# Two raw buffers for w_out2's staging, loaded a pair ahead, with its casts on ScalarE

**Profiler page.** How to read it: one execution, slowest core, us unless ns; L and a number is a source line. 1 busy time by engine, 2 the same in 40 slices (tenths; PEclk the granted TensorE clock), 3 DMA queues, 4 the chain that set the end, 5 groups by cost and what they waited for, 6 DMA issues and landing times.

```text
span 1386.8 us, 23089 instructions
## 1 busy us (share of the span) xinstructions
PE 1366.1 (99%) x8152; PEld 1120.6 (81%) x8152; DVE 1007.7 (73%) x1782; ACT 723.0 (52%) x1458; POOL 162.9 (12%) x212
## 2 busy tenths in 40 slices
PE   8999999999999999999999999999999999999999
PEld 6778787777778878888899888888888888888887
DVE  7887979797887878776567557955598457845665
ACT  4776666656656665665322334643365334733454
POOL 1131224142432422000000000000000000000000
PEclk9999999999999999999999999999999999999999
DMA  9888988897898867759879757675577557665355
GB/s 369 273 277 283 290 235 286 265 286 269 266 285 261 272 223 242 250 174 320 288 274 353 276 197 238 228 239 182 193 274 232 197 197 267 207 223 196 105 189 194
DMA packets 133456, 342.29 MB, mean 247 GB/s; under 512 B 27104, under 2 KB 63072, under 8 KB 123360
## 3 DMA queue, kind: packets, MB, share of 16 engines
q1 hardware_dynamic: 133200, 340.24, 73.0%
q10 hardware_dynamic: 144, 0.59, 0.1%
HBM read 277.87 MB, written 62.91 MB: 246 GB/s over the span
## 4 chain that ended last, share of the span: by engine, by line
PE 90%; DVE 8%; issue 1%; ACT 0%; DMA 0%; DVEq 0%; SPq 0%; ACTq 0%
PE banks L391 11%; PE banks L392 10%; PE banks L393 10%; PE banks L1096 7%; PE banks L1062 7%; PE banks L1063 7%; PE banks L1097 7%; PE banks L1095 7%; PE banks L1061 7%; PE banks L1177 4%; PE banks L1179 3%; PE banks L1178 3%; PE banks L900 2%; DVE g_ring L2125 2%; DVE m_operands L1909 1%
## 5 line engine op out<-in xcount | busy, mean ns | idle before, releaser
L391 PE MATMUL banks<-g_high,w_out_ring 128*128 128x512 f32 x640 | 257.1, 402 | 0.0
L392 PE MATMUL banks<-g_low,w_out_ring 128*128 128x512 f32 x640 | 251.2, 392 | 0.0
L393 PE MATMUL banks<-g_high,w_out_ring 128*128 128x512 f32 x640 | 249.7, 390 | 0.0
L1097 PE MATMUL banks<-g_high,w_out_ring 128*128 128x512 f32 x448 | 174.3, 389 | 0.0
L1095 PE MATMUL banks<-g_high,w_out_ring 128*128 128x512 f32 x448 | 174.3, 389 | 0.0
L1096 PE MATMUL banks<-g_low,w_out_ring 128*128 128x512 f32 x448 | 174.3, 389 | 0.0
L1061 PE MATMUL banks<-x_operands_wide,w_in_first 128*128 128x512 f32 x448 | 174.3, 389 | 0.0
L1062 PE MATMUL banks<-x_operands_wide,w_in_first 128*128 128x512 f32 x448 | 174.3, 389 | 0.0
L1063 PE MATMUL banks<-x_operands_wide,w_in_first 128*128 128x512 f32 x448 | 174.3, 389 | 0.0
L391 PEld LDWEIGHTS banks<-g_high,w_out_ring 128*128 128x128 f32 x640 | 120.0, 188 | 32.3 <-issue 16.7
L393 PEld LDWEIGHTS banks<-g_high,w_out_ring 128*128 128x128 f32 x640 | 120.3, 188 | 27.4
(11 more groups left out here) (260 smaller groups left out, 2695.2 us busy)
## 6 DMA issues: line engine op xcount, KB each, us to landing
w_out_ring<-w_out_parts_scratch SPq DMA_DIRECT2D x128, 512.0 KB, 5.3
w_out_ring<-w_out_operands_scratch SPq DMA_DIRECT2D x128, 512.0 KB, 3.9
w_in_ring<-w_in SPq DMA_DIRECT2D x32, 1024.0 KB, 7.6
w_in_first<-w_in_operands_scratch SPq DMA_DIRECT2D x30, 1024.0 KB, 5.0
w_in_first<-w_in_operands_scratch SPq DMA_DIRECT2D x30, 768.0 KB, 4.3
qT<-q_T SPq DMA_DIRECT2D x16, 576.0 KB, 8.4
x1T_scratch<-out_store SPq DMA_DIRECT2D x9, 1024.0 KB, 7.4
v_rows<-v_rows SPq DMA_DIRECT2D x8, 1024.0 KB, 7.4
```

The source lines that it names most:

```text
L391: nc.tensor.matmul(out, high, rhigh, start=first, stop=False)
L392: nc.tensor.matmul(out, high, rlow, start=False, stop=False)
L393: return nc.tensor.matmul(out, low, rhigh, start=False, stop=last)
L1097: last = nc.tensor.matmul(out, low, GH[:, ring, :], start=False, stop=kp == PF - 1, skip_group_check=True)
```

**Timings so far.**

| | before |
|---|---|
| time, median of 3 runs | 1390.59 us (1388.95 to 1390.7) |
| the profiled execution's own time | 1388.89 us |
| its span | 1386.8 us |
| TensorE matmuls busy | 1366.1 us (99%) |
| VectorE busy | 1007.7 us (73%) |
| ScalarE busy | 723.0 us (52%) |
| GpSimd busy | 162.9 us (12%) |
| granted TensorE clock | 1.00 |
| first and last start of a staged block's GpSimd work | 132.3 and 528.4 us |

**Reference program.**

```python
def _attn_ref(q, k, v, p):              # 8 batches, 8 heads, 576 tokens, head size 64, 32 packs
    p_packed = sm_attn(p, k, v)
    return sm_attn(q, p_packed, p_packed)

x = attn_out                            # 4608 x 512
h = x @ w_in1                           # 512 x 2048
x = (h - np.tanh(h)) @ w_out1           # 2048 x 512
h = x @ w_in2
out = (s * np.maximum(h, 0) ** 2 + b) @ w_out2
```

**Patch.** The raw blocks of w_out2 get a tile of their own, `W2R`, with two buffers (before, they lay in the half of `W2A` that the low parts overwrite). Block i's load is issued one pair before its own and waits for the splits of block i - 2, where before it waited for the store of block i - 1. The running sum and the low parts of the raw blocks now come ahead of the mixing on GpSimd. The three casts of a block move from GpSimd to ScalarE: the one of the raw blocks stands before the fourth tanh of the block's pair, the two of the mixed blocks before that of the next pair. The store of the raw blocks' parts now counts on the same semaphore as the other two.

```diff
--- before.py
+++ after.py
@@ -80,7 +80,7 @@
 OP_OF = {0: 0, 1: 2, 2: 6, 3: 4, 4: 7, 5: 5, 6: 3}
 G11, G21, G22, G12, GT1 = range(5)
 BLOCK_OF = {0: G11, 1: G21, 2: G11, 3: GT1, 4: G22, 5: G12, 6: G21}
-STAGED = 2 * 16
+STAGED = 3 * 16
 STAGE_AT = {p: i for i, p in enumerate((11, 13, 17, 19, 21, 25, 27, 29, 33, 35, 37, 41, 43, 45, 49, 51))}
 X_MIX_AT = {17: 0, 19: 1, 21: 2, 23: 3}
 X_HIGH_AT = {23: 0, 25: 1, 27: 2, 29: 3, 38: 4, 40: 5, 42: 6}
@@ -188,8 +188,8 @@
     AT_RAW = [at("probs2T_raw_even", [P, NPR, 2, U1], F32, G_AT + 34560),
               at("probs2T_raw_odd", [P, NPR, 2, U1], F32, G_AT)]
     GR = at("g1_ring", [P, 4, 2, S], F32, G_AT + 16128)
+    W2R = at("w_out2_raw", [P, 2, 4, P], F32, AR + 43008)
     W2A = at("w_out2_blocks", [P, 4, 2, P], F32R, G_AT + 50688)
-    W2A_RAW = at("w_out2_blocks_raw", [P, 4, 2, P], F32, G_AT + 50688)
     W2B = at("w_out2_s1_s3", [P, 2, 2, P], F32R, G_AT + 54784)
     W2B_RAW = at("w_out2_s1_s3_raw", [P, 2, 2, P], F32, G_AT + 54784)
     W2C = at("w_out2_s2_s4", [P, 2, 2, P], F32R, MB_AT + 28672)
@@ -327,9 +327,8 @@
     w_out1_out = [sem(f"w_out1_out{i}") for i in range(RING)]
     left_out = [sem(f"left_out{i}") for i in range(4)]
     left_in = [sem(f"left_in{i}") for i in range(2)]
-    w_out2_raw_in, w_out2_mixed = sem("w_out2_raw_in"), sem("w_out2_mixed")
+    w_out2_raw_in, w_out2_mixed = [sem(f"w_out2_raw_in{i}") for i in range(2)], sem("w_out2_mixed")
     w_out2_split, w_out2_out, w_out2_sum = sem("w_out2_split"), sem("w_out2_out"), sem("w_out2_sum")
-    w_out2_blocks_out = sem("w_out2_blocks_out")
     xb_in = [sem(f"x_block_in{i}") for i in range(4)]
     wc_moved = [sem(f"w_in2_moved{q}") for q in range(PF)]
     wc_first, wc_last = [sem(f"w_in2_first{i}") for i in range(2)], [sem(f"w_in2_last{i}") for i in range(2)]
@@ -485,9 +484,9 @@
                              ).then_inc(w_out1_out[i % RING], 16)
 
             def load_w_out2(i):
-                wait(sp, w_out2_blocks_out, 16 * i)
-                sp.dma_start(W2A_RAW[:, :, 1, :], w_out2[i, :, :].rearrange("p (a f) -> p a f", a=4)
-                             ).then_inc(w_out2_raw_in, 16)
+                wait(sp, w_out2_split, 3 * (i - 1))
+                sp.dma_start(W2R[:, i % 2, :, :], w_out2[i, :, :].rearrange("p (a f) -> p a f", a=4)
+                             ).then_inc(w_out2_raw_in[i % 2], 16)
 
             def staged_rows(i):
                 kp, m = divmod(i, 2)
@@ -496,7 +495,7 @@
 
             def store_w_out2_blocks(i):
                 sp.wait_ge(w_out2_split, 3 * i + 1)
-                sp.dma_start(staged_rows(i)[:, 0:4, :, :], read(W2A[:, :, :, :])).then_inc(w_out2_blocks_out, 16)
+                sp.dma_start(staged_rows(i)[:, 0:4, :, :], read(W2A[:, :, :, :])).then_inc(w_out2_out, 16)
 
             def store_w_out2_sums(i):
                 sp.wait_ge(w_out2_split, 3 * i + 2)
@@ -668,10 +667,10 @@
                         load_q(b + 2, 1)
                     if q == 7:
                         store_x(b - 1)
+                if p + 1 in STAGE_AT:
+                    load_w_out2(STAGE_AT[p + 1])
                 if p - 1 in STAGE_AT:
                     store_w_out2_blocks(STAGE_AT[p - 1])
-                if p in STAGE_AT:
-                    load_w_out2(STAGE_AT[p])
                 if b == B - 1:
                     if q == 0:
                         sp.wait_ge(packed_done, 2 * B)
@@ -680,7 +679,6 @@
                     if q == 1:
                         load_w_in2(1)
                     if q == 2:
-                        sp.wait_ge(w_out2_blocks_out, 16 * FC)
                         sp.wait_ge(w_out2_out, STAGED * FC)
                         sp.wait_ge(p4_done, NPAIRS - PF - PLAIN)
                         load_w_in2(7)
@@ -792,22 +790,10 @@
 
             pair_of = {i: p for p, i in STAGE_AT.items()}
 
-            def mix_w_out2(i):
+            def sum_w_out2(i):
                 kp, m = divmod(i, 2)
-                a11, a21, a12, a22 = (W2A_RAW[:, x, 1, :] for x in range(4))
-                s1, s3, s2, s4 = W2B_RAW[:, 0, 1, :], W2B_RAW[:, 1, 1, :], W2C_RAW[:, 0, 1, :], W2C_RAW[:, 1, 1, :]
                 total = WSUM[:, m:KX:2, :]
-                pool.wait_ge(w_out2_raw_in, 16 * (i + 1))
-                if i:
-                    pool.wait_ge(w_out2_out, STAGED * i)
-                pool.wait_ge(g_done, 4 * pair_of[i] + 4)
-                nc.gpsimd.tensor_tensor(s1, a21, a22, ALU.add).then_inc(w_out2_mixed, 1)
-                nc.gpsimd.tensor_tensor(s3, a11, a21, ALU.subtract).then_inc(w_out2_mixed, 1)
-                pool.wait_ge(w_out2_mixed, 4 * i + 1)
-                nc.gpsimd.tensor_tensor(s2, s1, a11, ALU.subtract).then_inc(w_out2_mixed, 1)
-                pool.wait_ge(w_out2_mixed, 4 * i + 3)
-                nc.gpsimd.tensor_tensor(s4, a12, s2, ALU.subtract).then_inc(w_out2_mixed, 1)
-                first, last = W2A_RAW[:, 0:2, 1, :], W2A_RAW[:, 2:4, 1, :]
+                first, last = W2R[:, i % 2, 0:2, :], W2R[:, i % 2, 2:4, :]
                 if kp == 0:
                     nc.gpsimd.tensor_tensor(total, first, last, ALU.add).then_inc(w_out2_sum, 1)
                 else:
@@ -816,24 +802,33 @@
                     pool.wait_ge(w_out2_sum, 2 * i - 1)
                     nc.gpsimd.tensor_tensor(total, total, last, ALU.add).then_inc(w_out2_sum, 1)
 
-            def high_w_out2(w, raw):
-                nc.gpsimd.tensor_copy(w[:, :, 0, :], raw[:, :, 1, :]).then_inc(w_out2_high, 1)
+            def mix_w_out2(i):
+                a11, a21, a12, a22 = (W2R[:, i % 2, x, :] for x in range(4))
+                s1, s3, s2, s4 = W2B_RAW[:, 0, 1, :], W2B_RAW[:, 1, 1, :], W2C_RAW[:, 0, 1, :], W2C_RAW[:, 1, 1, :]
+                nc.gpsimd.tensor_tensor(s1, a21, a22, ALU.add).then_inc(w_out2_mixed, 1)
+                nc.gpsimd.tensor_tensor(s3, a11, a21, ALU.subtract).then_inc(w_out2_mixed, 1)
+                pool.wait_ge(w_out2_mixed, 4 * i + 1)
+                nc.gpsimd.tensor_tensor(s2, s1, a11, ALU.subtract).then_inc(w_out2_mixed, 1)
+                pool.wait_ge(w_out2_mixed, 4 * i + 3)
+                nc.gpsimd.tensor_tensor(s4, a12, s2, ALU.subtract).then_inc(w_out2_mixed, 1)
 
             def low_w_out2(i, w, raw, part):
                 pool.wait_ge(w_out2_high, 3 * i + part + 1)
-                nc.gpsimd.tensor_tensor(w[:, :, 1, :], raw[:, :, 1, :], read(w[:, :, 0, :]), ALU.subtract
+                nc.gpsimd.tensor_tensor(w[:, :, 1, :], raw, read(w[:, :, 0, :]), ALU.subtract
                                         ).then_inc(w_out2_split, 1)
 
             for i in range(FC):
+                blocks, s13, s24 = W2R[:, i % 2, :, :], W2B_RAW[:, :, 1, :], W2C_RAW[:, :, 1, :]
+                pool.wait_ge(w_out2_raw_in[i % 2], 16 * (i // 2 + 1))
+                if i:
+                    pool.wait_ge(w_out2_out, STAGED * i)
+                pool.wait_ge(g_done, 4 * pair_of[i] + 4)
+                sum_w_out2(i)
+                low_w_out2(i, W2A, blocks, 0)
                 mix_w_out2(i)
                 pool.wait_ge(w_out2_mixed, 4 * i + 4)
-                pool.wait_ge(w_out2_sum, max(i + 1, 2 * i))
-                high_w_out2(W2A, W2A_RAW)
-                low_w_out2(i, W2A, W2A_RAW, 0)
-                high_w_out2(W2B, W2B_RAW)
-                high_w_out2(W2C, W2C_RAW)
-                low_w_out2(i, W2B, W2B_RAW, 1)
-                low_w_out2(i, W2C, W2C_RAW, 2)
+                low_w_out2(i, W2B, s13, 1)
+                low_w_out2(i, W2C, s24, 2)
 
         @block.tensor
         def _(pe):
@@ -1391,6 +1386,16 @@
                 act.wait_ge(w_ring_in[i % RING], 16 * (i // RING + 1))
                 nc.scalar.copy(WR[:, i % RING, 0, :], WR_RAW[:, i % RING, 1, :]).then_inc(w_out1_high, 1)
 
+            def high_w_out2_blocks(i):
+                act.wait_ge(w_out2_raw_in[i % 2], 16 * (i // 2 + 1))
+                wait(act, w_out2_out, STAGED * i)
+                nc.scalar.copy(W2A[:, :, 0, :], W2R[:, i % 2, :, :]).then_inc(w_out2_high, 1)
+
+            def high_w_out2_sums(i):
+                act.wait_ge(w_out2_mixed, 4 * i + 4)
+                nc.scalar.copy(W2B[:, :, 0, :], W2B_RAW[:, :, 1, :]).then_inc(w_out2_high, 1)
+                nc.scalar.copy(W2C[:, :, 0, :], W2C_RAW[:, :, 1, :]).then_inc(w_out2_high, 1)
+
             def norm1(n):
                 act.wait_ge(dve_stat, 2 * n + 2)
                 act.wait_ge(packed_done, n + 1)
@@ -1601,6 +1606,10 @@
                 if 1 <= b < B - 1 and q == 7:
                     at_high_part(b + 1, 1)
                     at_high_part(b + 1, 2)
+                if p in STAGE_AT:
+                    high_w_out2_blocks(STAGE_AT[p])
+                if p - 1 in STAGE_AT:
+                    high_w_out2_sums(STAGE_AT[p - 1])
                 tanh_pair(p, 3)
 
                 if b >= 1 and q == 1:
```

**Forecast.** TensorE was taken to bound the kernel, with about 12.7 us idle beside the staging. 1390.6 - 7.5 (idle time recovered) + 0.5 (ScalarE casts) = 1383.6 us; predicted 1383.5 us, range 1378 to 1390.5.

**Outcome.** The edit hardly moved the run time (+0.38%).

The changed kernel took 1395.1 us (median of 11 runs, 1390.75 to 1399.03) where the kernel before took 1389.99 us: a ratio of 1.0038, with a 95% interval of 1.0025 to 1.0052. It is about 5 us slower. The profiled execution of the changed kernel lies near the upper end of these runs (1399.03 us, span 1396.2 us), so its rows show the loss somewhat larger than the median does.

What follows compares the result with a forecast made beforehand.

Steps and rivals of the forecast that it cites:

- TensorE idle time recovered beside the staging: In the staging stretch: 60% of TensorE's 12.7 us idle time taken as recovered, 7.5 us off.
- the casts on ScalarE: Ahead of the fourth tanh: two stretches of casts, an estimated 0.7 us each, charged at 0.5 us in all.
- The bank that this tanh frees is wanted only in the next pair: At the fourth tanh: its freed bank is needed only one pair later, so added casts cost 0.5 us in all.
- What bounds the stage: In the staging stretch: TensorE, working 392.33 of 405 us; its 12.7 us idle is nearly all that can be won.
- the largest named part of it: In TensorE's idle time beside the staging: the weight load's wait for `add_pair`'s sum, 14.2 us over 15 times.
- How it would be won: Beside the staging: GpSimd starts some 6 us earlier, when VectorE works mostly from PSUM; 7.5 us recovered.
- The three casts taken off GpSimd: In each staged block: three casts fewer, about 2.1 us less GpSimd work, part of the 7.5 us gain.
- The way to the other side: VectorE's queue pushed, operand rounds late: 16 blocks each cost TensorE 0.4 us, nothing recovered, 1397 us; slower by over 0.2%: 0.09.

**Why the prediction was wrong.**

The forecast was 1383.5 us; the measured time was 1395.1 us, slower than the 1389.99 us before, and outside the range of 1378 to 1390.5. The forecast took 7.5 us off for TensorE idle time recovered beside the staging and added 0.5 us for the casts on ScalarE. The runs show about 12 us for the first and about 17 us for the second.

**The main cause** of the slower time is one wait on ScalarE. The change put three stores of a staged block on one semaphore, and made the new ScalarE cast of the raw block wait for all three of the block before, though its own data need only the first (the store of the raw blocks' parts; the other two store the mixed blocks). Where staged pairs lie two apart, the last of these stores, 6.2 to 7.9 us from issue to landing on the chain of work, had not landed when ScalarE came to the cast. ScalarE stood still 29.2 us over 10 blocks, with the fourth tanh of the pair behind the cast. VectorE's fourth subtraction waited for that tanh, and TensorE for the subtraction. Given the first store's own semaphore, and nothing else changed, the kernel took 1377.0 us where the kernel before took 1388.94 us beside it: the ratio went from 1.0038 to 0.9913. The wait alone, put in front of the tanh of a kernel whose ScalarE does none of the casts, cost 8.9 us (1386.15 against 1377.23). So the change is a gain of 12 us, from GpSimd's earlier start, and a loss of about 17 us, and the loss comes from one wait.

**The step that failed** is the price of what was added: "two stretches of ScalarE casts ahead of the fourth tanh, an estimated 0.7 us each", charged at 0.5 us in all. The casts were priced by their busy time, and the wait that comes with them was put at nothing; measured, this term is about 17 us. The casts are indeed cheap: with them on ScalarE and the wait cut to its own store the kernel took 1377.0 us, with them on GpSimd 1377.2. The wait in front of them was what counted. It could have been seen: the diff turns a semaphore of one store into one of three, and the stores' time to landing stands in the trace before as well (6.4 us for a store of the mixed blocks, the median of two in one stretch of 26 us). And since the change finishes the mixed blocks only behind ScalarE's casts in the next pair, the last store starts only some 4 us before ScalarE reaches the next block's cast (at 284.69 us and at 292.48 - 3.56 = 288.92 us in one place of the profile), and there it takes 7.71 us.

**"The bank that this tanh frees is wanted only in the next pair"** was also wrong. The fourth tanh also releases the fourth subtraction, and the attention's second scores wait for that one within the same pair. TensorE stood 9.3 us there over 5 places, up to 2.54 us at one. With the casts and their wait behind the tanh instead of in front of it the kernel took 1380.4 us, and this wait of TensorE was gone.

**What bounds the stage** was right: TensorE, with about 12.7 us of idle time beside the staging, nearly all that could be won. With the wait cut to its own store this idle time was 2.5 us, and the time fell by 12. But the largest named part of it was misread. It was given as 14.2 us over 15 times that the weight load waited for `add_pair`'s sum (VectorE's sum for a pair's products). Only 8.8 us of it (8 times) are the weight load's; 5.4 us (7 times) are the matmul's, and only these are part of the 12.7 us. The matmuls of the kT products waited 5.8 us for VectorE's subtractions, as much as for the sum.

**How it would be won** was right, and the size too small. 60% of the idle time (7.5 us) was taken as recovered. Without the wait the time fell by 12 us; 10 of them are TensorE's idle time in the staging stretch (12.7 to 2.5 us), and no row names the other 2. The reading behind it, that a VectorE subtraction of two SBUF operands is drawn out by GpSimd's work and the one from PSUM is not, holds in every run: over all seven kernels the first kind took up to 1178 to 1555 ns at its longest, the second 440 to 460 ns throughout. The sharpest test: with casts on GpSimd, two buffers and the early load, a start of GpSimd's block one subtraction later brought the time from 1377.2 back to 1388.5 us, and the mean of a subtraction with two SBUF operands in the staging stretch from 464 to 693 ns. TensorE's matmuls waited about 2 us for transfers in both. The Trainium skill, "SBUF — State Buffer", section "Who interferes with whom", says that a VectorE instruction with two SBUF inputs contends with a GpSimd instruction that reads SBUF, and one with at most one SBUF input, outside the two-port modes, does not. This case agrees: the 120 subtractions from PSUM took 443 to 459 ns in the kernel before, those from SBUF 398 to 1549.

**The three casts taken off GpSimd** were counted as part of the gain. They brought none that can be measured (0.2 us between the kernels with and without them on GpSimd). A block that begins at the fourth subtraction, or some us later when a store of the block before lands, is mostly out of the way of the next pair's subtractions either way: their mean in the staging stretch was 464 ns with the casts on GpSimd and 455 ns without, against 585 ns in the kernel before.

**The way to the other side** that was named (late tanh and earlier GpSimd work make the operand rounds late, 1397 us) had about the right time and part of the path, the late tanh and the operand sums, but not the cause: GpSimd's earlier work cost nothing, and the tanh was late by a wait, not by work.

What stays open is why wait and casts together cost about twice the wait alone (17 against 9 us). ScalarE's wait was longer with the casts (29.2 against 23.8 us), the cast stands between wait and tanh, and the profiled run lost 3.4 us to the lower clock; no run took these apart.

**What to carry to other kernels.**

When work moves to another engine, read what it must wait for there, and what stands behind it in that engine's order; its busy time was 0.6 us here and its wait 3 us. Buffers that are released by different stores want counters of their own, since one shared counter makes the earliest user wait for the last store. And GpSimd work that must run beside VectorE is best placed by what VectorE reads at the time: a shift of one subtraction was worth 11 us here, three casts fewer nothing that could be measured.

**What the runs showed of the hardware.**

TensorE's granted clock fell from 1.00 to 0.50 (2.4 to 1.2 GHz) for some 3.4 us after two short stops. In the profile of the changed kernel, by single microseconds (stretch, length, busy time and instructions of PE, PEld, DVE, ACT and POOL, granted clock, DMA share, GB/s), the stop of 2.54 us that ends at 293.95:

```profile
292.00:293.00 1.00, 0.00 (x0) 0.00 (x0) 0.00 (x0) 0.52 (x1) 0.00 (x0) 1.00 1.04 363
293.00:294.00 1.00, 0.05 (x7) 0.05 (x11) 0.56 (x2) 1.00 (x5) 0.00 (x0) 0.96 1.06 412
294.00:295.00 1.00, 1.00 (x16) 0.18 (x16) 0.97 (x3) 0.43 (x1) 0.79 (x2) 0.50 0.50 196
...
297.00:298.00 1.00, 1.00 (x5) 0.83 (x4) 0.72 (x2) 0.00 (x0) 1.00 (x3) 0.83 0.04 16
298.00:299.00 1.00, 1.00 (x8) 0.88 (x7) 0.00 (x0) 0.10 (x1) 0.61 (x2) 1.00 0.00 0
```

Here the clock fell within 0.1 us of TensorE taking up work again, not in the microsecond in which it only stood. A stop of 2.00 us that ended at 375.91 was followed by such a fall too. One of 2.26 us that ended at 212.97 was not (the stretch from 212 to 220 us has a granted clock of 1.00), so the length of the stop alone does not decide it. The runs of the changed kernel spread over 8.3 us, those with its wait removed over 1.8 us; their mean clocks were 0.996 to 1.000 in the first and 1.000 in the second.
